# Expert layers: the matmul passes of a PSUM bank in another order (4-byte passes first in layer 1, halves in turn in layer 2)

**Profile.** One profiled execution on the slowest core, in us unless ns is written; L12 is line 12 of the kernel. 1 busy time (PEld: TensorE's weight loads), 2 busy tenths in 40 slices (PEclk: granted clock), 3 DMA queues, 4 the chain that ended last, 5 costly groups with the idle time before them and its releaser, 6 DMA issues. The chain is left out here.

```text
span 3076.1 us, 81536 instructions
## 1 busy us (share of the span) xinstructions
PE 2812.8 (91%) x22933; PEld 2407.7 (78%) x22934; DVE 1899.2 (62%) x7285; ACT 1035.3 (34%) x2269; POOL 639.3 (21%) x620
## 2 busy tenths in 40 slices
PE   5777662899999999999999959999999999999998
PEld 4666552788888888888888848888888888888886
DVE  8887883588988989898898963232323232232322
ACT  3444542233333333333333313333333332333332
POOL 0455354011111111111111111111111111111111
PEclk9788886899999999999999989999999999999999
DMA  8466444333333332323232251222211211221210
GB/s 270 160 221 221 150 166 139 142 105 113 113 109 110 110 130 86 133 64 135 90 108 91 66 187 49 83 69 98 89 61 48 99 47 42 85 83 43 87 41 21
DMA packets 194629, 327.71 MB, mean 107 GB/s; under 512 B 21652, under 2 KB 137633, under 8 KB 188066
## 3 DMA queue, kind: packets, MB, share of 16 engines
q1 hardware_dynamic: 165474, 250.25, 25.4%
q0 software_dynamic: 28992, 75.94, 7.0%
HBM read 779.66 MB, written 135.23 MB: 297 GB/s over the span
## 5 line engine op out<-in xcount | busy, mean ns | idle before, releaser
L1160 PE MATMUL m_hbank<-m_xT_high,up_high 128*128 128x256 f32 x3296 | 1178.2, 365 | 7.1 <-DVE m_xT_low L956 6.9
L967 DVE SCALAR_TENSOR_TENSOR m_hT_low<-m_hbank,m_hT_high 128x512 bf16<-128x512 f32 x824 | 567.8, 689 | 997.1 <-ACT m_hT_high L1084 971.7
L1181 PE MATMUL m_ybank<-ring_high,m_hT_high 128*128 x3296 | 1178.1, 363 | 1.5 <-issue 1.5
L1182 PE MATMUL m_ybank<-ring_high,m_hT_low 128*128 x3296 | 945.9, 287 | 0.0
L1161 PE MATMUL m_hbank<-m_xT_low,up_high 128*128 128x256 bf16 x3296 | 938.4, 285 | 0.0
L1162 PE MATMUL m_hbank<-m_xT_high,up_low 128*128 128x256 bf16 x3296 | 915.1, 278 | 0.0
L1183 PE MATMUL m_ybank<-ring_low,m_hT_high 128*128 x3296 | 891.6, 270 | 0.0
L1084 ACT ACTIVATE m_hT_high<-m_hbank 128x512 fp32r<-128x512 f32 x824 | 490.2, 598 | 660.0 <-PE m_hbank L1162 654.4
L1160 PEld LDWEIGHTS m_hbank<-m_xT_high,up_high 128*128 128x128 f32 x3296 | 627.8, 190 | 62.0 <-issue 14.7
L1181 PEld LDWEIGHTS m_ybank<-ring_high,m_hT_high 128*128 128x128 f32 x3296 | 619.6, 188 | 54.3 <-issue 1.9
L979 DVE SCALAR_TENSOR_TENSOR m_product<-m_yr,m_gates 128x256 f32<-128x256 f32 x1648 | 598.6, 419 | 0.6 <-ACT m_yr L1115 0.6
(11 more groups left out here) (186 smaller groups left out, 2240.9 us busy)
## 6 DMA issues: line engine op xcount, KB each, us to landing
ring_high<-w_high SPq DMA_DIRECT2D x212, 1024.0 KB, 8.3
up_high<-w_high SPq DMA_DIRECT2D x208, 1024.0 KB
ring_low<-w_low SPq DMA_DIRECT2D x212, 512.0 KB, 9.1
up_low<-w_low SPq DMA_DIRECT2D x208, 512.0 KB
m_xt<-records SPq DMA_DIRECT2D x208, 258.0 KB, 2.7
m_raw<-in_weights SPq DMA_DIRECT2D x24, 698.0 KB, 5.7
w_high<-m_high SPq DMA_DIRECT2D x24, 698.0 KB, 3.3
raw<-in_weights SPq DMA_DIRECT2D x64, 256.0 KB
```

Of the source, the lines that this page charges most:

```text
L967: nc.vector.scalar_tensor_tensor(hT_low[:, j % 2, 2 * i:2 * i + 2, :], hbank[i][:].rearrange("p (c t) -> p c t", c=2), 0.0, hT_high[:, j % ...
L1160: nc.tensor.matmul(h, w, high, start=(c == 0), stop=False)
L1181: nc.tensor.matmul(y, high, ring_high[:, cols], start=(c == 0), stop=False)
L1182: nc.tensor.matmul(y, low, top_half(ring_high[:, cols]), start=False, stop=False)
```

**Timings so far.**

- median of 2 runs: 3052.76 us (3051.33 to 3054.19)
- span of the profiled execution: 3076.1 us
- PE matmuls busy: 2812.8 us (91%)
- PE weight loads busy: 2407.7 us (78%)
- DVE busy: 1899.2 us (62%)
- ACT, POOL busy: 1035.3 us, 639.3 us
- mean granted TensorE clock: 0.960

**Computes.**

```python
def reference(x, ...):                       # x: 8 x 3072 x 256
    x = real(fft(fft(x, axis=1), axis=2)).reshape(8 * 3072, 256)
    x = moe(x, gate by cosine with expert_emb / tau, w1, w2)     # layer 1
    return moe(x, gate by x @ w_gate, w1, w2)                    # layer 2

# a layer: E = 8 experts, D = 256, F = 1024, each token goes to its best expert
    for e in range(E):
        mask = expert_idx == e
        h = np.maximum(x[mask] @ w1[e], 0.0)
        out[mask] = gate_w[mask, None] * (h @ w2[e])
```

**Modification.** The same passes are issued, with the same operands and the same number, in another order. A tile's `up` in layer 1 issues the four B of a bank, then its eight s; in layer 2 it issues B for both halves, then the four s of both, for each chunk. `down` in layer 1 issues all 16 B of the tile, then its 32 s; in layer 2 it takes the two halves in turn for each chunk. The flag that opens an accumulation is now set only on the first matmul of a bank, since both halves are open at once. Semaphores, and what they wait for, stay; in `down` the one function now issues both halves.

```diff
+                            def big(f, c):
+                                at = c * FF + f * P
                                 h = hbank[i][:, (f % 2) * TILE:(f % 2 + 1) * TILE]
+                                nc.tensor.matmul(h, up_high[:, j % 2, at:at + P], xT_high[:, c, :],
+                                                 start=(c == 0 and f % 2 == 0), stop=False, skip_group_check=True)
+
+                            def small(f, c, part):
...
+                            pair = (2 * i, 2 * i + 1)
+                            if m == 0:
+                                for f in pair:
+                                    for c in range(2):
+                                        big(f, c)
+                                for f in pair:
+                                    for c in range(2):
+                                        small(f, c, 0)
+                                        last = small(f, c, 1)
+                            else:
                                 for c in range(2):
-                                    high, low = xT_high[:, c, :], xT_low[:, c, :]
-                                    at = c * FF + f * P
-                                    w, w_rest = up_high[:, j % 2, at:at + P], up_low[:, j % 2, at:at + P]
-                                    nc.tensor.matmul(h, w, high, start=(c == 0), stop=False)
-                                    nc.tensor.matmul(h, top_half(w), low, start=False, stop=False)
-                                    last = nc.tensor.matmul(h, w_rest, top_half(high), start=False, stop=(c == 1))
+                                    for f in pair:
+                                        big(f, c)
+                                    for part in range(2):
+                                        for f in pair:
+                                            last = small(f, c, part)
                             last.then_inc(h_ready, 1)
...
+                        if m == 0:
+                            for s in range(2):
+                                for c in range(FC):
+                                    big(s, c)
+                            for s in range(2):
+                                for c in range(FC):
+                                    small(s, c, 0)
+                                    last = small(s, c, 1)
+                        else:
+                            for c in range(FC):
+                                for s in range(2):
+                                    big(s, c)
+                                for part in range(2):
+                                    for s in range(2):
+                                        last = small(s, c, part)
+                        last.then_inc(y_ready, 1)
```

More of the change, by code:

```diff
@@ L1153, in up @@
                                 pe.wait_ge(hT_ready, g * 16 + (j * 4 + i - 3))
-                            for f in (2 * i, 2 * i + 1):
+                            def big(f, c):
+                                at = c * FF + f * P
                                 h = hbank[i][:, (f % 2) * TILE:(f % 2 + 1) * TILE]
-                                for c in range(2):
-                                    high, low = xT_high[:, c, :], xT_low[:, c, :]
-                                    at = c * FF + f * P
-                                    w, w_rest = up_high[:, j % 2, at:at + P], up_low[:, j % 2, at:at + P]
-                                    nc.tensor.matmul(h, w, high, start=(c == 0), stop=False)
-                                    nc.tensor.matmul(h, top_half(w), low, start=False, stop=False)
-                                    last = nc.tensor.matmul(h, w_rest, top_half(high), start=False, stop=(c == 1))
+                                nc.tensor.matmul(h, up_high[:, j % 2, at:at + P], xT_high[:, c, :],
+                                                 start=(c == 0 and f % 2 == 0), stop=False, skip_group_check=True)
@@ new lines, in small @@
+                            def small(f, c, part):
+                                at = c * FF + f * P
+                                h = hbank[i][:, (f % 2) * TILE:(f % 2 + 1) * TILE]
+                                if part == 0:
+                                    return nc.tensor.matmul(h, top_half(up_high[:, j % 2, at:at + P]), xT_low[:, c, :],
+                                                            start=False, stop=False, skip_group_check=True)
+                                return nc.tensor.matmul(h, up_low[:, j % 2, at:at + P], top_half(xT_high[:, c, :]),
+                                                        start=False, stop=(c == 1), skip_group_check=True)
@@ L1163, in up, with down @@
                             last.then_inc(h_ready, 1)
-                    def down(g, j, slot, s):
-                        if s == 0:
+                    def down(g, j, slot):
+                        if True:
                             t3 = j - 3
@@ L1176, in down @@
                             pe.wait_ge(hT_ready, g * 16 + (4 * j + 4))
-                        for c in range(FC):
-                            high, low = (a[:, j % 2, c, s * P:(s + 1) * P] for a in (hT_high, hT_low))
-                            cols = bass.ds(slot + c * DIM, DIM)
[L1180 to L1183, removed]
@@ L1184, in down, with big, small @@
-                        if s == 1:
-                            last.then_inc(y_ready, 1)
+                        def big(s, c):
+                            y = ybank[:, s * DIM:(s + 1) * DIM]
+                            nc.tensor.matmul(y, hT_high[:, j % 2, c, s * P:(s + 1) * P], ring_high[:, bass.ds(slot + c * DIM, DIM)],
+                                             start=(c == 0 and s == 0), stop=False, skip_group_check=True)
+                        def small(s, c, part):
+                            y = ybank[:, s * DIM:(s + 1) * DIM]
+                            cols = bass.ds(slot + c * DIM, DIM)
+                            if part == 0:
+                                return nc.tensor.matmul(y, hT_low[:, j % 2, c, s * P:(s + 1) * P], top_half(ring_high[:, cols]),
+                                                        start=False, stop=False, skip_group_check=True)
+                            return nc.tensor.matmul(y, top_half(hT_high[:, j % 2, c, s * P:(s + 1) * P]), ring_low[:, cols],
+                                                    start=False, stop=(c == FC - 1), skip_group_check=True)
@@ L1210, in body @@
                                 turn_x(g, j + 2)
-                            down(g, j, slots[j], 0)
-                            down(g, j, slots[j], 1)
+                            down(g, j, slots[j])
                     groups(pe, body)
```

**Predicted.** TensorE alone was taken to bound layer 2; in layer 1 DVE stood close behind, its chain a floor. Terms 38 - 2 + 18 + 7 = 61 us off the 3052.8 median gave 2992 us, 8-in-10 range 2970 to 3056.

**Outcome.** Faster: a run takes 1.4% less time than it did.

The changed kernel takes 3009.45 us (3008.78 to 3010.11, 2 runs) against 3052.76: ratio 0.9862, 95% interval 0.9842 to 0.9882. That is 43 us less (36 to 48 by the interval), where 61 were forecast. The interval excludes 1; at 1.4% the gain is within 2%, the band to which the prediction gave 0.48.

What follows compares the result with a forecast made beforehand.

Steps and rivals of the forecast that it cites:

- six passes in 0.69 us: Sign in layer 2: six passes would take 0.69 us instead of 0.71.
- DVE's waits for 92: Sign in layer 1: DVE would wait only for its loop jump, near 92 us in the window; 110 would refute.
- the price of B to B: On TensorE, consecutive B start 0.110 us apart, the load's own cadence, hidden behind the previous B's 0.107 of streaming.
- The step from B to s costs: On TensorE, each bf16 load behind a B is exposed, 0.023 us a step; removing steps saves 38 us in layer 2.
- The boundary, 2 us back in layer 2: At layer 2's group boundaries the faster array waits 0.07 us longer, 25 times, giving back 2 us.
- DVE's chain is a floor in layer 1: In layer 1 DVE's own work and jump take 47.55 us a group, above TensorE's four tiles of 11.40.
- The idle time is gone: In layer 1's window, DVE's 0.69 us a group of waiting for TensorE disappears, saving 18 us.
- The tiles outside that window, 7 us: Layer 1's eight tiles before the window and three at the end, bound by TensorE, save 0.62 us each.
- A: Rival: 4-byte loads don't hide behind B, so B to B costs 0.217 us; 3420 us in all; chance 0.09.
- B: Rival: the 0.023 us belongs to each B, so B to B is 0.133; 3053 or 3055 us; chance 0.10.
- C: Rival: DVE's 4 us jump in layer 1 depends on something the faster TensorE moves; 2953 us; chance 0.05.
- D: Rival: PE's new idle time lets layer 1's clock fall to 1.2 GHz; 3054 to 3111 us; chance 0.06.

Runs made afterwards that it cites:

- e5: Changed kernel, layer 2 alone altered: nearly every pass goes to the other half of the bank, with 32 steps from B to s a tile; 3039.1 us.
- e6: Changed kernel, layer 2 alone altered: two B then four s, all into one half of the bank, 16 steps from B to s a tile; 3012.6 us.
- e12: All B of a bank first in both layers, each B of layer 2's `up` working on 128 of its 256 columns; 2964.7 us.
- e2: Changed kernel with layer 1 put back in triples, so only layer 2 has the new order; 3026.8 us.
- e7: Changed kernel with DVE's loop of layer 1 written over eight tiles a pass instead of four; 2989.5 us.
- e1: Changed kernel with layer 2 put back in triples, so only layer 1 has the new order; 3037.5 us.
- e8: Kernel before the change with DVE's loop of layer 1 over eight tiles a pass; 3050.0 us.
- e10: Changed kernel with all B of a bank first in both layers and DVE's layer 1 loop over eight tiles a pass; 2974.9 us.
- e11: All B of a bank first in both layers, DVE's layer 1 loop over eight tiles a pass, and layer 1's subtraction on GpSimd; 3001.2 us.
- e9: Changed kernel with layer 1's one subtraction of 1396 columns in four tiles moved from DVE to GpSimd; 3015.3 us.

**Why the prediction came out as it did.**

Direction, mechanisms and range were right; the median lies 17 us above the forecast. Of the signs that the prediction named, six passes in 0.69 us came; the others came in part: 11.66 us a tile in layer 2 for 11.5, 47.91 a group in layer 1 for 47.6, 100.6 us of DVE's waits for 92 (and not the 110 that would have refuted it), PE's waits 1 us a group for 2. The gaps go back to one term, the price of B to B.

- **The step from B to s costs, and going to the other half or not is nothing:** right, shown by e5 and e6.
- **The price of B to B, "I take 0.110": the step of the sum that was too good.** It is 0.118, so a step that goes is worth 0.015 and not 0.023. The argument from L661 was right in kind (the load hides, 0.217 is refuted), but its reasoning "which B's 0.107 just fills" took the longer of two nearly equal times, and e12 shows that they don't overlap wholly. In layer 2 this makes 16 x 0.015 = 0.24 us a tile for 0.37: 25 us for 38. Measured 23.6 in the trace with the boundaries, 25 in e2.
- **The boundary, 2 us back in layer 2:** 66 for 51 ns a tile, 1.5 us. Right.
- **DVE's chain is a floor in layer 1, at 47.55 us a group:** right, shown by e7, where half of its jumps are gone and TensorE's passes are the same. With DVE's 0.26 us of remaining wait off, the changed kernel's chain is 47.65.
- **"The idle time is gone", 18 us:** it went from 0.69 to 0.26. This is the same term again: TensorE's tile is 11.63 and not 11.40. The group gave 0.51 us, 11 us in 22 groups.
- **The tiles outside that window, 7 us:** layer 1 as a whole gave 14.8 us by the trace, so 3 to 4 are left for these. Again 27 x 0.015 a tile instead of 0.62 us, 11 tiles. The two layers gave 14.8 + 23.6 us by the traces and the rest of the kernel 1.6; the 3 us up to 43 lie within the interval.
- **Rivals.** A is refuted (0.118 for 0.217), as is what the Trainium skill's rule on row groups (TensorE: Matmul & The Clock Gate, The mechanism) would give. B was nearer than I had it: it stood at 0.133, and 0.118 is a third of the way to it from the forecast's 0.110. C did not come, DVE's jump is 4.0 still. D did not come: PE is idle 1 us at a boundary and the clock stays at 1.00. PE's idle time was forecast at nearly 2.

What stays open: why DVE's jump takes 4 us. That it is the jump, and no wait, stands in the traces' records of DVE's own sequencer. With four tiles a pass and the subtraction on DVE (the kernel before, the changed one, e1 to e6 and e12) 3.5 to 3.85 us pass from the loop's compare-and-branch (L851) to DVE's next instruction of any kind. With eight tiles a pass it is 2.8 to 3.1, with the subtraction (e7, e8, e10) or without it (e11). In e9, with four tiles and one operation and one wait fewer, it is 0.26 to 0.30, and the 1.40 us before its first bank are a true wait (ACT ended that bank at 1107.32). Layer 2's loop, with a sixth of the instructions, has 0.2 to 0.3. So it isn't the operation itself, as e11 lacks it too, and it doesn't grow evenly with the length of the loop's code; where it sets in, between e9's loop and one that is two instructions longer, was not tried. Nor was the version that follows from this, a loop a few instructions shorter with the subtraction still on DVE.

**What to carry to other kernels.**

Read the starts of matmuls and loads, not their lengths: what an order of passes can win is the distance less the streaming, here 0.036 us in 0.356, and a change of operand width from 4 bytes to bf16 had 0.015 of it, so group passes of one width. When two times that should overlap are nearly equal, price the pair above the longer one. And before adding up what TensorE saves, look up how long the next engine really waits for it: here 0.69 us in a group of 48, beside a loop jump that the waits list under another engine's name.

**What the runs showed of the hardware that I had not expected.**

- The loop jump of DVE in layer 1 leaves 3.9 to 4.2 us of idle time with four tiles a pass and 2.8 to 3.1 us with eight; with four tiles and one operation and one wait fewer the jump itself took 0.26 us. Two groups a pass, changing nothing else, brought 20 us.
- A DVE operation of 0.42 us stood for 3.55 us beside a GpSimd subtraction of 3.20 us.
- In runs of 4 to 16 passes, 4-byte loads behind 256 columns of float32r come 0.116 to 0.118 us apart, behind 128 columns 0.111; the two of a pair 0.109 to 0.113.
